# Bonus diagonal placed in the scores' buffer, and one product that turns y back and makes its logits

### Which function is being tuned?

```python
# B=2, H=8, S=768, head_dim=48; D=384, E=8, F=1024, all float32
for t in range(S):
    kt, vt, rt = (k[:, :, t], v[:, :, t], r[:, :, t])
    cur = np.einsum('bhd,bhe->bhde', u[None] * kt, vt)          # the bonus u, for the token itself
    y[:, :, t] = np.einsum('bhd,bhde->bhe', rt, state + cur)
    state = w[None, :, :, None] * state + np.einsum('bhd,bhe->bhde', kt, vt)
x = y.transpose(0, 2, 1, 3).reshape(B, S, D)
logits = x @ w_gate; local_gate = sigmoid(x @ w_local)          # 8 + 1 columns
# the expert of a token: argmax of its logits, or that of the token before it where local_gate >= 0.5
# out = p[e] * (relu(x @ w1[e]) @ w2[e]); then layer norm, two more products, residual
```

### Which lines change?

The bonus is no longer multiplied with v. ScalarE writes, ahead of the mask, a diagonal matrix with the bonus on it into each head's block of `sc`, and VectorE copies the scores over it where the triangle is set (`copy_predicated`). The turned-back y then needs no addition. The product that turns y back has a moving operand of 105 columns per pair of heads: 96 columns of the identity and the 9 columns of the gate weights for those heads. The second transposition, its copy and the separate logits product are gone; the four partial logits of a chunk are kept in `parts` and summed by VectorE when experts are chosen. The order within a pass changes on every engine, the routing of the first eight chunks starts one pass earlier (`ROUTED` 9 instead of 10), the `kr` ring has four buffers instead of three, the first loads have another order, the last two half loads of expert weights come two passes later, and register loads of the routing's counts lose the argument that skipped their bounds check at run time.

```diff
-        ROUTED = NT - 2
-        HALF_WEIGHTS = (2, 4, 6, 8)
+        ROUTED = PHASES[0][1] + 1
+        HALF_WEIGHTS = (2, 4, 8, 10)
+        SCB = ((2, 3), (1, 7))
             return nc.values_load_multi_w_load_instructions(
-                meta[0:1, a:b], engines=(eng.engine,), min_val=0, max_val=most,
-                skip_runtime_bounds_check_because="counts of rows that there are, and of their tiles")[1]
+                meta[0:1, a:b], engines=(eng.engine,), min_val=0, max_val=most)[1]
...
 # sync: first loads
-            load_t(0)
-            load_t(1)
-            load_v(0)
             load_kr(0)
             sp.dma_start(ub[:], u.broadcast_to([P, D])).then_inc(s_u_in, 16)
+            load_t(0)
+            load_kr(1)
+            load_t(1)
+            load_v(0)
             for i in range(1, NT):
                 if i + 1 < NT:
+                    load_kr(i + 1)
                     load_t(i + 1)
-                load_kr(i)
                 load_v(i)
...
 # scalar
-            def dg_times_v(j):
-                b = j % B
-                for h in range(H):
-                    last = act.activation(dv[b][:, h, :], vn[j % VRING][:, h, :], ACT.Copy, scale=dg[b][:, h:h + 1])
-                return last
+            def diagonal(i):
+                act.wait_ge(s_dg, i + 1)
+                need(act, s_yp, i - B + 1)
+                for h in range(2):
+                    for n in range(NP):
+                        x = 2 * n + h
+                        last = act.activation(sc[i % B][:, h, n, :], ident[:], ACT.Copy, scale=dg[i % B][:, x:x + 1])
+                    last.then_inc(s_dm, 1)
...
-            for i in range(NT + 2):
+            for i in range(NT + 1):
...
+                j = i - 2
+                if 0 <= j < NT - 1:
+                    act.wait_ge(s_x, j + 1)
+                    act.copy(parts[:, j], bank[4][:, 0:NP * TB].rearrange("p (n c) -> p n c", n=NP)[:, :, TURN:TB]).then_inc(s_lg, 1)
...
-                if i >= 2:
-                    act.wait_ge(s_xt, i - 1)
-                    act.copy(xTa[:], bank[7][:, 0:D]).then_inc(s_xc, 1)
...
+                if i + 1 < NT:
+                    diagonal(i + 1)
...
-                if i >= 2:
-                    act.wait_ge(s_lp, i - 1)
-                    act.copy(LG[:, i - 2, :], bank[7][:, D:D + E + 1]).then_inc(s_lg, 1)
...
 # vector
-                    dve.tensor_tensor(X[:, j, 0:D].rearrange("p (h d) -> p h d", h=H),
-                                      bank[4][:].rearrange("p (h d) -> p h d", h=H)[:, :, 0:Dh], dv[j % B][:], ALU.add).then_inc(s_x, 1)
+                dve.tensor_copy(X[:, j, 0:D].rearrange("p (n c) -> p n c", n=NP),
+                                bank[4][:, 0:NP * TB].rearrange("p (n c) -> p n c", n=NP)[:, :, 0:TURN]).then_inc(s_x, 1)
...
                     for h in range(2):
-                        dve.tensor_tensor(sc[b][:, h], bank[2 + h][:].rearrange("p (n t) -> p n t", n=NP),
-                                          causal[:].unsqueeze(1).broadcast_to([P, NP, P]), ALU.mult).then_inc(s_sc, 1)
+                        dve.wait_ge(s_dm, 2 * i + h + 1)
+                        dve.copy_predicated(sc[i % B][:, h], causal[:].bitcast(I32).unsqueeze(1).broadcast_to([P, NP, P]),
+                                            bank[SCB[i % B][h]][:].rearrange("p (n t) -> p n t", n=NP)).then_inc(s_sc, 1)
...
 # tensor
-                if i >= 2:
-                    pe.wait_ge(s_x, i - 1)
-                    need(pe, s_lg, i - 2)
-                    for q in range(KD):
-                        last = pe.transpose(bank[7][:, q * P:(q + 1) * P], X[:, i - 2, q * P:(q + 1) * P], ident[:])
-                    last.then_inc(s_xt, 1)
...
-                if i >= 2:
-                    pe.wait_ge(s_xc, i - 1)
-                    if i == 2:
-                        pe.wait_ge(s_small, 16 * 2)
-                    for q in range(KD):
-                        last = pe.matmul(bank[7][:, D:D + E + 1], xTa[:, q * P:(q + 1) * P], wg[:, q, :],
-                                         start=(q == 0), stop=(q == KD - 1))
-                    last.then_inc(s_lp, 1)
...
+                    need(pe, s_lg, j)
                     for n in range(NP):
-                        last = pe.transpose(bank[4][:, n * P:(n + 1) * P], yTs[:, n, :], ident[:])
+                        last = pe.matmul(bank[4][:, n * TB:(n + 1) * TB], yTs[:, n, :], turner[:, n, :], start=True, stop=True)
                     last.then_inc(s_bk, 1)
```

More of the change, by code:

```diff
@@ L48, in program @@
     RING = 3
+    KRING = 4
     VRING = 4
+    TURN = 2 * Dh
+    TB = TURN + E + 1
     WT = 2
@@ L174, in program @@
         tin = [at("rows", 13312 + 4096 * i, f"tin{i}", [P, 2, NP, P])[0] for i in range(RING)]
-        kr = [attn(f"kr{i}", [P, 2, H, Dh]) for i in range(RING)]
+        kr = [attn(f"kr{i}", [P, 2, H, Dh]) for i in range(KRING)]
         vn = [attn(f"vn{i}", [P, H, Dh]) for i in range(VRING)]
@@ L185, in program @@
         dg = [sb(f"dg{b}", [P, H]) for b in range(B)]
-        dv = [attn(f"dv{b}", [P, H, Dh]) for b in range(B)]
-        xTa = attn("xTa", [P, D])
+        turner = attn("turner", [P, NP, TB])
+        parts = attn("parts", [P, NT, NP, E + 1])
         yTs = attn("yTs", [P, NP, P])
@@ L216, in program @@
         s_t = [sem(f"rkT_in{b}") for b in range(RING)]
-        s_kr = [sem(f"kr_rows_in{b}") for b in range(RING)]
+        s_kr = [sem(f"kr_rows_in{b}") for b in range(KRING)]
         s_v = [sem(f"v_in{b}") for b in range(VRING)]
@@ L530, in scale_r, with times_k @@
                 pool.tensor_tensor(rT[i % 3][:], tin[i % RING][:, 0], wp, ALU.mult).then_inc(s_rT, 1)
+            def times_k(i):
+                need(pool, s_rku, i - B + 1)
+                pool.wait_ge(s_kr[i % KRING], 16 * (i // KRING + 1))
+                pool.tensor_tensor(rk[i % B][:], kr[i % KRING][:, 1].rearrange("p h d -> p (h d)"),
+                                   kr[i % KRING][:, 0].rearrange("p h d -> p (h d)"), ALU.mult).then_inc(s_rk, 1)
+            times_k(0)
             pool.wait_ge(s_tab, 1)
             scale_r(0)
-            for i in range(NT + 2):
[L535 to L541, removed]
-                if i + 1 < NT:
[L543 to L550, removed]
+            for i in range(NT):
+                if i + 1 < NT:
+                    times_k(i + 1)
                 j = i - 2
@@ L617, in exps @@
                 act.activation(pe_[:, slice(*PHASES[ph])], le[:, slice(*PHASES[ph])], ACT.Exp).then_inc(s_exp, 1)
-            for i in range(NT + 2):
+            act.wait_ge(s_ident, 1)
+            for h in range(2):
+                act.copy(turner[:, :, h * Dh:(h + 1) * Dh],
+                         ident[:, h * HALF:h * HALF + Dh].unsqueeze(1).broadcast_to([P, NP, Dh]))
+            diagonal(0)
+            act.wait_ge(s_small, 16 * 2)
+            act.copy(turner[:, :, TURN:TB], wg[:]).then_inc(s_turn, 1)
+            for i in range(NT + 1):
                 if i in HALF_WEIGHTS:
@@ L854, in _ @@
             dve.wait_ge(s_const, 1)
-            for i in range(NT + 2):
+            for i in range(NT + 1):
                 j = i - 2
-                if 0 <= j < NT:
-                    dve.wait_ge(s_bk, j + 1)
-                    dve.wait_ge(s_dvp, j + 1)
-                    dve.tensor_tensor(X[:, j, 0:D].rearrange("p (h d) -> p h d", h=H),
-                                      bank[4][:].rearrange("p (h d) -> p h d", h=H)[:, :, 0:Dh], dv[j % B][:], ALU.add).then_inc(s_x, 1)
+                if j >= 0:
+                    take_x(j)
                 if i == ROUTED:
@@ L866, in _ @@
                     carry_on(0)
+                if i == ROUTED + 2:
+                    chosen(0)
+                    exp_sums(0)
+                    gate(0)
                 if 0 <= j < NT - B:
@@ L1144, in _ @@
             halves = [slice(h * HALF, h * HALF + Dh) for h in range(2)]
[L1145 to L1159, removed]
-                if i >= 2:
-                    pe.wait_ge(s_x, i - 1)
-                    need(pe, s_lg, i - 2)
-                    for q in range(KD):
-                        last = pe.transpose(bank[7][:, q * P:(q + 1) * P], X[:, i - 2, q * P:(q + 1) * P], ident[:])
-                    last.then_inc(s_xt, 1)
-                if i == ROUTED + 2:
-                    counts(0)
+            for i in range(NT + 1):
                 j = i - 1
-                if 0 <= j < NT:
+                if j >= 0:
                     b = j % B
@@ L1184, in _ @@
                     last.then_inc(s_yp, 1)
[L1185 to L1188, removed]
-                    expert_columns(0)
-                if i >= 2:
-                    pe.wait_ge(s_xc, i - 1)
-                    if i == 2:
-                        pe.wait_ge(s_small, 16 * 2)
-                    for q in range(KD):
-                        last = pe.matmul(bank[7][:, D:D + E + 1], xTa[:, q * P:(q + 1) * P], wg[:, q, :],
-                                         start=(q == 0), stop=(q == KD - 1))
```

(17 more changed lines are left out.)

93 lines of the change are left out of this document (55 added, 38 removed).

### What does the profiler show before the change?

How to read it: one execution, slowest core, us unless ns; L and a number is a source line. 1 busy time by engine, 2 the same in 40 slices (tenths; PEclk the granted TensorE clock), 3 DMA queues, 4 the chain that set the end, 5 groups by cost and what they waited for, 6 DMA issues and landing times.

```text
span 403.2 us, 7428 instructions
## 1 busy us (share of the span) xinstructions
PE 371.2 (92%) x2792; PEld 344.3 (85%) x2792; DVE 218.5 (54%) x410; ACT 146.4 (36%) x296; POOL 135.4 (34%) x134
## 2 busy tenths in 40 slices
PE   7899999601999999999999999999999999999993
PEld 7788888501999999999999998889988899888993
DVE  6987668568275563737556696973224632233010
ACT  1556667400446373544637364521012310122000
POOL 5999872474506153260615210501100001000010
PEclk9999999955899999999999999999999999999998
DMA  6999950154958767495652702400000000100000
GB/s 195 401 399 387 381 221 2 62 198 146 383 170 343 262 250 286 163 369 180 260 199 78 274 3 51 149 2 20 29 31 0 2 20 21 39 1 2 20 36 24
DMA packets 17017, 61.06 MB, mean 151 GB/s; under 512 B 2128, under 2 KB 9808, under 8 KB 14672
## 3 DMA queue, kind: packets, MB, share of 16 engines
q10 hardware_dynamic: 2592, 29.89, 19.7%
q1 hardware_dynamic: 11952, 22.72, 16.3%
q0 software_dynamic: 2432, 7.92, 5.1%
HBM read 49.42 MB, written 11.10 MB: 150 GB/s over the span
## 4 chain that ended last, share of the span: by engine, by line
PE 86%; POOL 3%; DMA 2%; issue 2%; DVE 2%; SPq 2%; ACT 1%; DVEq 0%; ACTq 0%; POOLq 0%
PE bank L1233 24%; PE bank L1235 24%; PE bank L1234 23%; POOL xsort L523 3%; PE bank L1154 2%; PE bank L1182 2%; PE bank L1176 2%; PE bank L1195 2%; DMA vn<-in_rows_v 2%; PE bank L1213 1%; PE bank L1206 1%; PE bank L1245 1%; PE bank L1228 1%; PE bank L1164 1%; DVE split L373 1%
## 5 line engine op out<-in xcount | busy, mean ns | idle before, releaser
L368 ACT CAST split<-raw 128x1024 fp32r<-128x1024 f32 (+1 forms) x60 | 59.3, 1006 | 0.0
L1233 PE MATMUL bank<-xT,split 128*128 128x256 f32 x192 | 55.2, 287 | 3.8 <-DVE xT L936 3.8
L373 DVE TENSOR_TENSOR split<-raw,split 128x1024 fp32r<-128x1024 f32 (+1 forms) x40 | 53.1, 1349 | 3.6 <-DMA xsort<-X,cpos 1.8
L1235 PE MATMUL bank<-xT,split 128*128 128x256 f32 x192 | 55.0, 286 | 0.0
L1234 PE MATMUL bank<-xT,split 128*128 128x256 f32 x192 | 55.0, 286 | 0.0
L602 POOL DMA_INDIRECT out<-orow,cpos x12 | 11.7, 974 | 127.1 <-DVE orow L1065 127.1
L373 POOL TENSOR_TENSOR split<-raw,split 128x1024 fp32r<-128x1024 f32 (+1 forms) x20 | 46.8, 2363 | 11.4 <-ACT split L368 11.3
L1233 PE MATMUL bank<-split,h2T 128*128 128x384 f32 x144 | 48.6, 338 | 0.0
L1235 PE MATMUL bank<-split,h2T 128*128 128x384 f32 x144 | 48.2, 335 | 0.0
L1234 PE MATMUL bank<-split,h2T 128*128 128x384 f32 x144 | 48.2, 334 | 0.0
L729 ACT ACTIVATE h2T<-bank 128x512 fp32r<-128x512 f32 x36 | 21.5, 598 | 72.8 <-PE bank L1235 70.7
(11 more groups left out here) (163 smaller groups left out, 683.4 us busy)
## 6 DMA issues: line engine op xcount, KB each, us to landing
raw<-in_wexp ACTq DMA_DIRECT2D x16, 1536.0 KB, 9.1
tin<-in_rkT SPq DMA_DIRECT2D x12, 512.0 KB, 6.9
kr<-in_rows_kr SPq DMA_DIRECT2D x12, 384.0 KB, 7.5
raw<-in_wch ACTq DMA_DIRECT2D x2, 2304.0 KB, 9.5
xsort<-zeros SPq DMA_DIRECT2D x8, 388.0 KB
X<-xsort SPq DMA_DIRECT2D x8, 388.0 KB, 6.1
ysort<-yrow POOLq DMA_DIRECT2D x8, 388.0 KB, 7.2
X<-ysort SPq DMA_DIRECT2D x3, 776.0 KB, 6.1
```

The costliest lines, as they stand in the source:

```text
L368: act.copy(hi, src).then_inc(s_hi, 1)
L373: eng.tensor_tensor(lo, src, hi.bitcast(F32), ALU.subtract).then_inc(s_lop if c < POOL_CK else s_lod, 1)
L1233: pe.matmul(dst, stationary[0], moving[0], start=first, stop=False)
L1235: return pe.matmul(dst, stationary[1], moving[0], start=False, stop=last)
```

### How long did it take before?

| | |
|---|---|
| time, median of three runs | 405.97 us |
| time of the profiled execution: its span | 403.2 us |
| TensorE matmul busy | 371.2 us (92%) |
| VectorE / ScalarE / GpSimd busy | 218.5 / 146.4 / 135.4 us |
| stretch 22 to 66 us (chunk loop), TensorE / VectorE / ScalarE / GpSimd busy | 44.00 / 33.94 / 29.19 / 36.19 us of 44 |
| the same stretch, granted clock, DMA | 1.00, 301 GB/s |
| stretch 75 to 101 us (routing, scatter), TensorE busy | 5.11 us of 26 |
| first scatter starts / last scatter starts / first expert product starts | 75.30 / 89.47 / 100.58 us |

### What was predicted before the run?

TensorE was taken to bound the chunk loop, with the whole gain coming through an earlier first scatter. Passes 5.6 us, loop's end about 1.5, start about 1, less perhaps 0.5 for checks: 7.6 us, giving 398.4 us, range 394.5 to 403.0.

### What happened to the run time?

The kernel now needs 0.86% more time.

The kernel after takes 409.65 us (median of six runs, 408.79 to 410.45), the kernel before 405.79 us beside it (405.06 to 407.0). The ratio is 1.0086 with a 95% interval of 1.0066 to 1.0107: 0.9% slower, where 398.4 us was forecast. The profiled execution has a span of 407.6 us (before: 403.2).

A forecast was written before the change was run, and what follows sets the result against it.

The forecast's parts named there:

- 4.85 us for 5.54: Chunk loop: a pass of 5.54 us shrinks by 0.7 to 4.85 us, if TensorE stays the limit.
- the new product at 1.1 us: TensorE, each pass: four added full float32 products, estimated as eight instructions at 0.13 to 0.15 us, 1.1 us.
- the way to the other side: VectorE's masking: a predicated copy over 1.4 us instead of 0.68 ends near 408 us; slower by over 0.3%: 0.07.
- the place: Chunk loop: TensorE is the limit, busy all 44 us from 22 to 66 us at full clock.
- The start was forecast about 1 us earlier: Kernel start, ahead of the loop's steady passes: a gain of about 1 us.
- eight passes save 5.6 us: Chunk loop, fourth pass (21.7 us) to first scatter: some eight shorter passes save 5.6 us.
- the loop's end 1.5: End of chunk loop: about 1.5 us from no second transposition to wait for and routing a pass earlier.
- 34 of 44 us: VectorE's load before the change, in the chunk loop's stretch from 22 to 66 us.
- without much room: Chunk loop: VectorE's and ScalarE's changed work both fit a pass of 4.85 us, but narrowly.
- the bounds checks on register loads give back perhaps 0.5 us, mostly hidden: Register loads of the routing's counts: run-time checks cost perhaps 0.5 us of the gain, mostly hidden.

### Why was the prediction wrong?

The forecast was 398.4 us; the kernel takes 409.65 us, 0.9% more than before. The main cause is an order of two transfers that the change turned round, at the start of the experts. With only the third expert's weight loads issued some 5 us later the changed kernel took 404.94 us against 406.38 of the kernel before beside it: slower by 0.9% became faster by 0.5%.

By the two traces the changed kernel loses 4.4 us, where 7.6 were to be gained:

| stretch | forecast, us gained | measured |
|---|---|---|
| start, to chunk 0's product of scores and v | 1.0 | -3.0 |
| from there to the first scatter | 5.6 + 1.5 | 4.3 |
| from the scatter to the end of the experts | -0.5 | -5.7 |

**The pass got shorter, as forecast.** Forecast were 4.85 us for 5.54, with the new product at 1.1 us; measured were 4.78 and 1.07. The predicated copy, feared as the way to the other side, costs 0.73 us against 0.68. This step was right, and so was the place: TensorE set the pass before the change.

**The start was forecast about 1 us earlier; it is 3.0 us later.** The bonus used to be added at the end of a chunk. It now stands ahead of the mask, and so the k and r rows and the bonus vector load ahead of the turned rows, and VectorE makes the first bonus ahead of the scaling of k. The first scores start at 11.22 us instead of 7.99, and the product of scores and v behind them at 16.36 instead of 13.38. The old order of loads alone made it worse (411.28 us, scores at 12.82, product at 19.21), because VectorE then waited for the bonus vector ahead of scaling k. TensorE's idle time of 3.6 us before the scores came with a clock of 0.62 of full afterwards, and 24 filler products stood on the path behind them. With the weights issued later, 60 fillers moved into the idle time, the first mask ahead of the next bonus, the routing reordered, and chunk 0's y copied ahead of the second diagonal, the product starts at 13.85 us and the kernel takes 402.81 us.

**That eight passes save 5.6 us and the loop's end 1.5 was wrong by what stands between the passes.** More than eight passes gain: ten from chunk 0 to chunk 10 save 7.6 us. Two stalls take 1.15 us back (passes of 5.43 and 5.28 us; with GpSimd's constants for the routing made ahead of the loop and ScalarE's split of weights behind the diagonal both were 4.78). The two passes that also route the first eight chunks last 5.80 and 6.98 us instead of 4.78 each, 3.2 us back. TensorE's waits in the stretch 12 to 76 us name their releasers:

```profile
PE bank L1213 <- DVE stsum L908: 1.8, 2, 1.5
PE bank L1228 <- ACT yTs L652: 1.7, 2, 1.3
PE bank L1187 <- DVE sc L917: 1.2, 3, 0.6
```

The forecast compared VectorE's load with the pass, found "34 of 44 us" and called it "without much room", and then priced the routing as if there were room. In the kernel after VectorE is busy 25.96 of the 30 us from 27 to 57 us, with 4.78 us passes. What is added to its stream (choosing the experts of eight chunks alone takes 2.1 us, from 55.7 to 57.8 us) lengthens the pass: a new order of the routing left the two passes at 12.6 us together, where the kernel after has 12.8. With the bonus left out of ten chunks they fell to 10.4 us and the time to 401.49 us; that takes work from VectorE and ScalarE together, so which of the two sets these passes is not parted. Routing a pass earlier was worth some 2 to 3 us, not a pass of 4.78. The ledger closes: 7.6 saved, 3.0 + 1.15 + 3.2 given back, and 1.0 between chunk 10's product and the scatter, make the first scatter 1.3 us earlier, as measured.

**That the bounds checks on register loads give back perhaps 0.5 us, mostly hidden, was the step with the largest error: 5.7 us were lost.** The checks add about 2.5 us to SyncE's register loads, and that time by itself is hidden. What stands behind them was not looked at. Behind them on SyncE stands the read of the second tile's rows, and that read had left only 0.6 us ahead of 3 MB of expert weights from ScalarE. After the change the loop ends sooner, so the weights leave 1.4 us earlier, and the read leaves 2.4 us later, 3.2 us behind them. It takes 10.6 us instead of 3.3; TensorE waits 3.6 us and then works at a clock of 0.59 for 3 us. The same checks in the kernel before cost 2.1 us (408.45), and nothing (ratio 1.0002) once the weights are issued later there too. An earlier zero fill, which still left the read 0.9 us behind the weights, gained nothing (410.28 us).

What was only argued, and stays open: that the 2.0 us gap of TensorE near 226 us in the two kernels without fillers comes from the number or place of its instructions. Why a kernel with the two stalls cured as well, but chunk 0's y not copied early, took 405.49 us is open too.

### What carries over to other kernels?

Before pricing a delay on a queue by its length, find the transfer behind it and the large transfer that it leaves ahead of; where the margin is under a microsecond (0.6 here), the loss follows the large transfer's time (this read took 7.3 us longer) and not the delay. When a change makes the bounding engine's pass shorter, compare each other engine's load with the new pass in the busiest pass, the one with extra work, and not in the average one. When work moves from the end of a chunk ahead of its main product, follow the first chunk through the pipeline by itself, with every in-order engine's queue.

### What did the runs show of the hardware?

- Idle time of TensorE can cost twice. After 3.6 us without work at the start the granted clock was 0.62 from 12 to 16 us, after 3.6 us in the experts 0.59 from 115 to 118 us, after 2.4 us 0.50 from 20 to 24 us; 60 small products laid into the first of these gaps kept it at 1.00. Not every gap did so: with 1.2 us idle between 64 and 68 us the changed kernel stayed at 1.00. At 0.5 (1.2 GHz instead of 2.4) a product of 0.17 us takes 0.32.
- One value loaded into a register with a bounds check takes SyncE 0.25 us, ten of them 2.5 us (from 92.4 to 94.9 us). The way from one row read to the next across these loads is 4.7 us (90.86 to 95.54) and 2.1 without the checks (92.13 to 94.21).
- A read of 0.39 MB took 3.3 us ahead of 3 MB on another engine's queue, and 9.1, 10.6 and 13.0 us when it left 2.9, 3.2 and 0.9 us behind them.
- VectorE's product of two 128x384 operands in SBUF took 0.56 us while GpSimd waited for a load (at 8.08 us) and 0.95 us beside GpSimd's work (at 46.63 us). In the Trainium skill, the page "SBUF — State Buffer", section "Who interferes with whom", says of the shared port pair that it is an exclusive lock between VectorE and GpSimd. The trace agrees: a third such product took 1.61 us from 12.55 us on, while GpSimd's instruction beside it ran from 12.04 to 13.75 us. That this wait is part of the 34 us that the forecast took as VectorE's work is argued from these rows.
- A diagonal of 128x128 by a ScalarE copy with a scale per row takes 0.31 us (eight in 2.45 us), against 0.24 us for 48 columns before (eight in 1.91 us). 80 more columns cost 0.07 us, so by an estimate from these two some 0.2 us of each is not columns.
